# All 24 attention chunks of TensorE in one loop whose code is walked once, empty, ahead of the work

## Chip, cores, metric

One NeuronCore of a Trainium2 chip (trn2) runs the whole program. The metric is the device time of one execution in microseconds; lower is better. Engines are named as in the profile: PE (TensorE matmul), PEld (its weight loads), DVE (VectorE), ACT (ScalarE), POOL (GpSimd), SP (SyncE, which here only issues DMAs).

## What is computed

```python
f = 1.0 / (1.0 + np.exp(-f_logit))                       # q, k, v, f: (4, 8, 768, 48)
for t in range(S):
    state = f[:, :, t, :, None] * state + np.einsum('bhd,bhe->bhde', k[:, :, t], v[:, :, t])
    y[:, :, t] = np.einsum('bhd,bhde->bhe', q[:, :, t], state)
x = y.transpose(0, 2, 1, 3).reshape(3072, 384)
# soft mixture of 8 experts x 4 slots
logits = x @ phi                                          # (3072, 32)
dispatch = softmax(logits, axis=0); combine = softmax(logits, axis=1)
slot_out[e] = relu((dispatch.T @ x)[e] @ w1[e]) @ w2[e]
x = combine @ slot_out
# dense layer
return elu(x @ w_in) @ w_out                              # (384, 2048), (2048, 384)
```

## The kernel before

**Stages.** The attention recurrence is done in 24 chunks of 128 tokens (N = 24; six chunks for each of four batches), from about 12 to 155 us of the span. Then come the softmax over tokens, the two expert layers, and from about 204 us six groups of 512 tokens of the dense layer (`groups`, L280, with a loop of its own over groups 1 to 4).

**One chunk on PE** (`chunk`, L1034): `updates` (k^T v of the two halves, 16 matmuls that the trace shows as 32), `scores` (16, shown as 32), `turn_q` and `turn_k` of the next chunk (4 transposes each), in one chunk of four `slots_by_token` (L1017, 12 matmuls shown as 24) and in one of four `turn_logits` (L1024), `running_sum` of a later pair of chunks (4), `turn_x` (L1012, 3 transposes of the last chunk's output), then `past_values` (16, shown as 32) and `values` (16, shown as 32). Every matmul is issued with a weight load. Between them PE waits on some fourteen semaphores: buffers and results of DVE and ACT.

**Order of the chunks in PE's code.** First comes a part that I call the opening (L1091 to L1106): two running sums and the first `turn_q` and `turn_k`. Chunks 0 to 2 are then written out one by one (HEAD = 3, L1108), chunks 3 to 22 are five trips of a loop over four chunks (L1110, with `hint_back_edge=True`), and chunk 23 is written out again with `last=True` (L1113). In the loop the semaphore counts are worked out in registers, and each wait is followed by `tick` (L298), an increment of a semaphore that nobody waits for. Chunks 0 and 23 and the groups of four that begin before chunk 4 leave out what they do not need: no `turn_x` in chunk 0, no `slots_by_token` in chunk 1, no `turn_logits` in chunk 2, no `turn_q` and `turn_k` in chunk 23, where the transpose of `least` (L1054) stands in their place. Behind the loop come `turn_x` of the last chunk (L1116) and `slots` for four chunks (L1027).

**The other engines** have each chunk written out. ACT: `softplus` (L495) of the forget gates, `scales`, `keep_q`, `keep_k`, `keep_xt`, `keep_lt`. DVE: `clamp`, `trailing_p` (L680, which releases the opening's first matmul by the semaphore `p_low`), `scale`, the state, and the copy of each chunk's output (L765), which goes through two buffers `x_now` for chunks 2 to 21 (`staged`, L303) and from there by POOL (`move_x`, L458) to `x_sb`.

**SP's queue** (L316 to L433) issues all loads in one order written by hand. Gates come in two buffers `f_ring` (384 KB each, by pairs of chunks); q and k in three. Behind chunk 22's `turn_x` (`xt_done`, L371) it issues the rest of one expert matrix and then the last six of 24 blocks of w1 (L378, 512 KB each), w_in, and the w2 matrices, each behind a semaphore of the stage that frees its place.

Of the kernel before, what the change touches and what calls it, by code (L numbers as in the profile page):

```python
# [29 lines left out]
def build(nc, q, k, v, f_logit, phi, w1, w2, w_in, w_out, out):  # L30
# [22 lines left out]
    HEAD = 3  # L53
# [7 lines left out]
    assert C % 2 == 0 and (N - HEAD - 1) % GR == 0 and H * D == DM and E * KC == N and NS == 32 and SUB == PAIR  # L61
# [11 lines left out]
    with ctx:  # L73
# [43 lines left out]
        at = [w1a_at + (N - 2) * F1 * 4]  # L117
        p_lo = [place(f"p_lo{i}", [P, H, 2 * D], F32R, at=at) for i in range(2)]
        ones_later = place("ones_later", [P, 2, 2 * P], at=at)
        assert at[0] <= w1a_at + N * F1 * 4  # L120
# [9 lines left out]
        assert at[0] <= x_at  # L130

# [95 lines left out]
        f_in = [sem(f"f_in{i}") for i in range(2)]  # L227
# [21 lines left out]
        x_moved = sem("x_moved")  # L249
# [52 lines left out]

        staged = range(HEAD - 1, N - 2)  # L303

# [12 lines left out]
        def _(sp):  # L317
            def load_f(m):
                sp.dma_start(f_ring[m % 2][:], f_pairs[m // (C // 2), m % (C // 2)]).then_inc(f_in[m % 2], 16)
# [11 lines left out]
            load(sp, "k", 1)  # L331
            load(sp, "q", 2)
            load(sp, "k", 2)
            sp.wait_ge(p_low, 1)
            load_f(2)
            sp.dma_start(phi_sb[:], phi.rearrange("(c p) s -> p c s", p=P)).then_inc(phi_in, 16)
            sp.wait_ge(p_low, 2)
# [6 lines left out]
            sp.wait_ge(p_low, 3)  # L344
# [6 lines left out]
            for n in range(N):  # L351
                if n % (N // LATE) != N // LATE - 1:
                    i = n - n // (N // LATE)
                    sp.dma_start(w1_sb[:, i, :], w1_rows[i]).then_inc(w1_in, 16)
                if n % 2 == 0 and n + 2 < N:
                    turn_rows(n // 2 + 1)
                if n % 2 == 1 and (n + 5) // 2 + 2 < NP:
                    sp.wait_ge(p_low, (n + 5) // 2 + 1)
                    load_f((n + 5) // 2 + 2)
# [12 lines left out]
            sp.wait_ge(x_moved, N - HEAD - 1)  # L372
            sp.dma_start(w2_sb[1][:, FC1 - FC1 // B:FC1, :], w2_rows[1][:, FC1 - FC1 // B:FC1, :]).then_inc(w2_in[1], 16)
            sp.wait_ge(k_scaled, N)
            for i in range(N - LATE, N):
                if i == N - 2:
# [4 lines left out]
            sp.wait_ge(q_turned, N)  # L381
# [27 lines left out]
            sp.wait_ge(lg_kept, NQ)  # L409
            sp.wait_ge(x_moved, N - HEAD - 1)  # L410
# [26 lines left out]
        def _(pool):  # L437
# [20 lines left out]
            def move_x(n):  # L458
                pool.wait_ge(x_kept, n + 1)
# [15 lines left out]
            pool.wait_ge(zero_ok, 10)  # L475
# [18 lines left out]
        def _(act):  # L494
            def softplus(m):  # L495
                f = flat(f_ring[m % 2])
# [27 lines left out]
            def keep_xt(n):  # L524
                act.wait_ge(xt_done, n + 1)
# [8 lines left out]
            load(act, "v", 1)  # L534
            softplus(0)
# [4 lines left out]
            keep_k(0)  # L540
            scales(2)
            softplus(2)
            scales(3)

            for n in range(N):
# [17 lines left out]
                if n == N - 4:  # L563
                    act.wait_ge(rise_done, N)
                    act.sem_inc(rise_done, 2)
            flag = read_flag(act)
            keep_xt(N - 1)
# [75 lines left out]
        def _(dve):  # L643
# [12 lines left out]
            dve.memset(mx4[:], -3.0e38).then_inc(zero_ok, 1)  # L656
# [4 lines left out]
            dve.memset(state[0][:], 0.0).then_inc(zero_ok, 1)  # L661
# [8 lines left out]
            dve.wait_ge(zero_ok, 10)  # L670
# [4 lines left out]
            def clamp(m):  # L675
                f = flat(f_ring[m % 2])
                dve.wait_ge(f_in[m % 2], 16 * (m // 2 + 1))
                dve.tensor_scalar(f, f, -CLAMP, None, ALU.max).then_inc(clamped, 1)

            def trailing_p(m):  # L680
# [3 lines left out]
                dve.tensor_tensor(flat(p_lo[m % 2]), flat(f_ring[m % 2]), flat(p_hi[m % 2]).bitcast(F32),  # L684
# [14 lines left out]
            def keep_logits(g):  # L699
                dve.wait_ge(lg_done, g + 1)  # L700
                four = ps_lg.rearrange("p (n s) -> p n s", n=GR)
                if g >= 1:
                    dve.wait_ge(mx_kept, g)
# [5 lines left out]
            trailing_p(0)  # L709
            trailing_p(1)  # L710
            scale(0)
            clamp(2)
            scale(1)

            for n in range(N):
# [9 lines left out]
                else:  # L725
                    dve.wait_ge(state_ready, n)
# [25 lines left out]
                if n == N - 1:  # L752
                    dve.wait_ge(least_turned, 1)
                    step(dve.tensor_reduce(least[0:1, 1:2], bank[1][0:1, 0:W], AX.X, ALU.min))
                    dve.tensor_scalar(unsafe[:], least[0:1, 1:2], math.exp(-SAFE), None,
                                      ALU.is_lt).then_inc(flag_ready, 1)
                    flag = read_flag(dve)
                dve.wait_ge(y_done, n + 1)
                x = x_sb[:, n, :]
                if n in staged:  # L760
                    x = x_now[n % 2][:]
                    if n - 2 in staged:
                        dve.wait_ge(xt_done, n - 1)
                        dve.wait_ge(x_moved, n - HEAD)
                dve.tensor_copy(x.rearrange("p (g r d) -> p r g d", g=HP, r=2), ps_y).then_inc(x_kept, 1)  # L765
            keep_logits(NQ - 1)
            dve.wait_ge(x_kept, N)
            dve.wait_ge(lg_kept, NQ)
            dve.wait_ge(mx_kept, NQ)
# [176 lines left out]
        def _(pe):  # L946
# [87 lines left out]
            def chunk(n, r, four, first=False, last=False):  # L1034

                looped = not isinstance(n, int)

                def wait(semaphore, count):
                    pe.wait_ge(semaphore, count)
                    if looped:  # L1040
                        tick(pe)

                if first:
                    wait(q_ready, n + 1)
                wait(k_ready, n + 1)
                if not first:
                    wait(state_ready, n)
# [3 lines left out]
                if last:  # L1051
                    pe.wait_ge(xt_kept, n - 1)
                    pe.wait_ge(least_done, 1)
                    pe.transpose(bank[1][0:1, 0:W], least[0:W, 0:1], ident[0:W, 0:W]).then_inc(least_turned, 1)  # L1054
                else:
                    if looped or n >= 2:
                        wait(xt_kept, n - 1)
                    wait(q_scaled, n + 2)
                    turn_q(r + 1)
                    wait(k_scaled, n + 2)  # L1060
                    turn_k(r + 1)
                if not first:
                    wait(x_kept, n)
                grouped = looped or n > GR
                if r == 1 and grouped:
                    slots_by_token()
                if r == 2 and grouped:
                    wait(lt_kept, four)
                    turn_logits()
                pair = r // 2  # L1070
# [4 lines left out]
                if not last:  # L1075
                    wait(q_ready, n + 2)
                if not first:
                    turn_x(x_now[(r + 1) % 2][:] if looped else x_sb[:, n - 1, :])
                if r == 1 and grouped:
                    wait(lt_kept, four)  # L1080
                if r == 2 and grouped:
                    wait(mx_kept, four)
                    wait(lg_kept, four)
# [7 lines left out]
            pe.wait_ge(ident_ok, 2)  # L1091
            pe.wait_ge(later_ok, 3)
            pe.wait_ge(zero_ok, 10)
            pe.wait_ge(p_low, 1)
            running_sum(0, 0)
            running_sum(1, 0)
            pe.wait_ge(q_scaled, 1)
            turn_q(0)
            pe.wait_ge(k_scaled, 1)
            turn_k(0)  # L1100
            pe.wait_ge(p_low, 2)
            pe.wait_ge(rise_done, 2)
            running_sum(0, 1)
            running_sum(1, 1)
            pe.wait_ge(phi_in, 16)
            pe.wait_ge(select_ok, 1)  # L1106
# [12 lines left out]
            pe.wait_ge(xt_kept, N)  # L1119
# [3 lines left out]
            def general(_):  # L1123
                pe.wait_ge(lg_kept, NQ)
# [13 lines left out]
            pe.wait_ge(x_moved, N - HEAD - 1)  # L1138
# [169 lines left out]
```

## Time and profile before

| | us |
|---|---|
| median of 3 runs | 443.13 (440.9 to 448.28) |
| the profiled execution, its own time | 441.97 |
| its span, first to last instruction | 440.3 |
| mean granted TensorE clock | 0.959 |
| PE busy | 395.7 |
| DVE busy | 293.3 |
| ACT busy | 214.5 |

The span is cut into windows and chains below; what lies outside the span (441.97 against 440.3, so 1.67 us) is taken as unchanged. "issue" in a chain is time in which the engine waited for nothing that the profile shows. "q8 instruction" is a DMA queue that fetches code.

### The profile page before, as it was taken

To read this page: it belongs to the slowest core of one execution; us is meant where nothing else is said; L and a number is where in the kernel's file an instruction comes from. 1 tells how busy PE (TensorE), PEld (TensorE's weight loads), DVE (VectorE), ACT (ScalarE), POOL (GpSimd) and SP (SyncE) were. 2 spreads that over 40 slices of the span, in tenths; PEclk is the share of its full clock that TensorE was granted. 3 is DMA by queue.
4 is the path that set the end of the run, shared out by engine and by line. 5 is a ranking of instruction groups with operands and counts; after the bars stand their busy time and mean duration, and the time that the engine had idled before them with its cause. 6 is when DMAs were issued, how large, how long until landed. Compare 5 with 4: busy or idle time off the path is not lost.

```text
span 440.3 us, 12538 instructions
## 1 busy us (share of the span) xinstructions
PE 395.7 (90%) x5207; PEld 345.6 (79%) x5207; DVE 293.3 (67%) x553; ACT 214.5 (49%) x386; POOL 51.5 (12%) x59
## 2 busy tenths in 40 slices
PE   0778869999999579996999999999999999999995
PEld 0667658788878463343989999999999999999995
DVE  6667548777775126306997777777777777777771
ACT  3766537777643001117645544554554454455441
POOL 2222322223320000006410000000000000000000
PEclk9989989999999758998899999999999999999999
DMA  9669987999978798990000100010010001002002
GB/s 193 133 158 257 256 237 173 286 264 261 276 191 261 272 334 331 342 377 5 1 1 0 46 27 1 1 71 0 0 71 0 0 0 71 0 0 72 1 0 73
DMA packets 101565, 55.54 MB, mean 126 GB/s; under 512 B 90400, under 2 KB 95520, under 8 KB 100640
## 3 DMA queue, kind: packets, MB, share of 16 engines
q1 hardware_dynamic: 76576, 50.44, 39.3%
q10 hardware_dynamic: 24960, 4.72, 5.9%
q8 instruction: 18, 0.29, 0.3%
q14 instruction: 11, 0.09, 0.1%
HBM read 50.38 MB, written 4.72 MB: 125 GB/s over the span
## 4 chain that ended last, share of the span: by engine, by line
PE 82%; DVE 6%; ACT 5%; issue 4%; DVEq 0%
PE xy_bank L1274 7%; PE bank L1275 7%; PE bank L1274 7%; PE xy_bank L1276 7%; PE bank L1276 7%; PE xy_bank L1275 7%; PE xy_bank L1006 5%; PE xy_bank L997 3%; PE bank L958 3%; PE pair_bank L987 3%; PE bank L966 3%; PE bank L1014 2%; PE bank L1252 2%; PE pair_bank L1252 2%; PE bank L971 2%
## 5 line engine op out<-in xcount | busy, mean ns | idle before, releaser
L908 DVE TENSOR_SCALAR g_e<-g_e 128x512 f32<-128x512 f32 x96 | 47.4, 494 | 44.5 <-ACT g_e L613 44.5
L1274 PE MATMUL bank<-w_hi,g_hi 128*128 128x384 f32 x192 | 65.1, 339 | 4.7 <-DVE g_lo L918 4.7
L918 DVE TENSOR_TENSOR g_lo<-g_sb,g_hi 128x512 fp32r<-128x512 f32 x96 | 65.5, 683 | 0.1
L1275 PE MATMUL bank<-w_lo,g_hi 128*128 128x384 f32 x192 | 65.3, 340 | 0.0
L1274 PE MATMUL xy_bank<-w_hi,g_hi 128*128 128x384 f32 x192 | 65.1, 339 | 0.0
L1276 PE MATMUL xy_bank<-w_hi,g_lo 128*128 128x384 f32 x192 | 64.6, 336 | 0.0
L1275 PE MATMUL xy_bank<-w_lo,g_hi 128*128 128x384 f32 x192 | 64.5, 336 | 0.0
L1276 PE MATMUL bank<-w_hi,g_lo 128*128 128x384 f32 x192 | 64.5, 336 | 0.0
L617 ACT ACTIVATE g_hi<-g_sb 128x512 fp32r<-128x512 f32 x96 | 60.0, 625 | 5.6 <-DVE g_sb L913 5.5
L613 ACT ACTIVATE g_e<-bank 128x512 f32<-128x512 f32 x48 | 28.6, 598 | 54.5 <-PE bank L1252 54.5
L613 ACT ACTIVATE g_e<-pair_bank 128x512 f32<-128x512 f32 x48 | 28.7, 597 | 47.7 <-PE pair_bank L1252 47.7
L1274 PEld LDWEIGHTS bank<-w_hi,g_hi 128*128 128x128 f32 x192 | 36.3, 189 | 5.6 <-issue 4.1
L1275 PEld LDWEIGHTS bank<-w_lo,g_hi 128*128 128x128 f32 x192 | 36.3, 189 | 3.8
L1274 PEld LDWEIGHTS xy_bank<-w_hi,g_hi 128*128 128x128 f32 x192 | 36.3, 189 | 1.3 <-DVE o_sb L924 1.3
L1276 PEld LDWEIGHTS bank<-w_hi,g_lo 128*128 128x128 f32 x192 | 36.4, 189 | 0.0
L1275 PEld LDWEIGHTS xy_bank<-w_lo,g_hi 128*128 128x128 f32 x192 | 36.3, 189 | 0.0
L1276 PEld LDWEIGHTS xy_bank<-w_hi,g_lo 128*128 128x128 f32 x192 | 36.3, 189 | 0.0
L913 DVE TENSOR_TENSOR g_sb<-bank,g_e 128x512 f32<-128x512 f32 x48 | 33.2, 692 | 1.7
L913 DVE TENSOR_TENSOR g_sb<-pair_bank,g_e 128x512 f32<-128x512 f32 x48 | 33.2, 692 | 1.6
L469 POOL COPY row<-fall 32x384 f32<-32x384 f32 x24 | 23.7, 989 | 63.4 <-ACT fall L511 43.5
L1006 PE MATMUL xy_bank<-v_ring,a_sb 64*64 64x48 f32 x768 | 28.7, 225 | 0.2 <-issue 0.2
L518 ACT ACTIVATE q_t<-bank 128x512 f32<-128x512 f32 x24 | 14.2, 593 | 27.0 <-PE bank L966 27.0
(167 smaller groups left out, 664.1 us busy)
## 6 DMA issues: line engine op xcount, KB each, us to landing
w_sb<-in_moe_w_dram SPq DMA_DIRECT2D x24, 512.0 KB, 5.7
w_sb<-in_moe_w_dram SPq DMA_DIRECT2D x16, 384.0 KB, 5.9
w_sb<-in_moe_w_dram SPq DMA_DIRECT2D x4, 1536.0 KB, 8.4
f_ring<-in_f_logit_dram SPq DMA_DIRECT2D x12, 384.0 KB, 5.1
v_ring<-in_v_dram ACTq DMA_DIRECT2D x24, 192.0 KB, 4.7
q_ring<-in_q_dram SPq DMA_DIRECT2D x24, 192.0 KB, 5.1
k_ring<-in_k_dram SPq DMA_DIRECT2D x24, 192.0 KB, 5.2
out_dram<-o_sb SPq DMA_DIRECT2D x6, 768.0 KB, 3.5
```

Of the source, the lines that this page charges most:

```text
L469: pool.tensor_copy(row[96:P, :, 0:D, n % 2, :], fall[n % 2][96:P].rearrange("p (g r) d -> p r d g", r=2)).then_inc(row_done, 1)
L518: act.activation(q_t[n % 2][:], ps_q, ACT.Copy).then_inc(q_ready, 1)
L613: act.activation(g_e[fc % DEEP][:], half[fc % DEEP], ACT.Exp).then_inc(exp_done, 1)
L617: act.activation(g_hi[fc % DEEP][:], g_sb[fc % DEEP][:], ACT.Copy).then_inc(hi_done, 1)
L908: dve.tensor_scalar(g_e[r][:], g_e[r][:], -1.0, 0.0, ALU.add, ALU.min).then_inc(low_done, 1)
L913: dve.tensor_tensor(g_sb[r][:], half[r], g_e[r][:], ALU.max).then_inc(g_made, 1)
L918: dve.tensor_tensor(g_lo[r][:], g_sb[r][:], g_hi[r][:].bitcast(F32), ALU.subtract).then_inc(lo_done, 1)
L1006: last = pe.matmul(sub(ps_y, i)[:, par, g, :], sub(a_sb, i)[:, par, g, :], sub(ring["v"][r], i)[:, 2 * g + par, :], start=False, stop=True ...
L1252: pe.matmul(half[fc % DEEP], w_g[:, P * fc:P * fc + P], tokens, start=True, stop=True).then_inc(h_done, 1)
L1274: pe.matmul(o, hi, w_hi[:, fc, :], start=fc == 0, stop=False)
L1275: pe.matmul(o, hi, w_lo[fc // (FC2 // 2)][:, fc % (FC2 // 2), :], start=False, stop=False)
L1276: last = pe.matmul(o, lo, w_hi[:, fc, :], start=False, stop=fc == FC2 - 1)
```

## The change

PE runs all 24 chunks in one loop of six trips over four chunks, without a hint. Around it stands an outer loop of two passes. In pass 0 the inner loop makes one trip in which a branch ahead of each chunk skips it; then the opening runs. In pass 1 the inner loop makes its six trips and the opening is skipped. So that every chunk can be the same code, the first and the last one do what they left out: chunk 0 turns a zeroed `x_now` buffer, chunk 1 and 2 do the products with phi on zeroed `xt_sb` buffers (four memsets on POOL), chunk 23 turns q and k once more, and counts of semaphores move by one (some are raised by a memset or an increment of their own). `least` is turned behind the loop. The gates get a third buffer, so load 2 is issued ahead of q2 and k2, and the order on DVE is clamp(2), trailing_p(1), on ACT softplus(2), scales(2). Chunks 0 to 22 are `staged`, and SP's last loads wait for `xt_done` of N and `x_moved` of N - 1.

```diff
-            def chunk(n, r, four, first=False, last=False):
-
-                looped = not isinstance(n, int)
+            def chunk(four, r):
...
+                n = 4 * four + r
+                pair = r // 2
...
                 def wait(semaphore, count):
                     pe.wait_ge(semaphore, count)
-                    if looped:
-                        tick(pe)
-
-                if first:
-                    wait(q_ready, n + 1)
+                    tick(pe)
+
+                if r == 0:
+                    wait(q_ready, n + 1)
                 wait(k_ready, n + 1)
-                if not first:
-                    wait(state_ready, n)
+                wait(state_ready, n + 1)
                 wait(v_in[r], 16 * four + 16)
                 updates(r)
                 scores(r)
-                if last:
-                    pe.wait_ge(xt_kept, n - 1)
-                    pe.wait_ge(least_done, 1)
-                    pe.transpose(bank[1][0:1, 0:W], least[0:W, 0:1], ident[0:W, 0:W]).then_inc(least_turned, 1)
...
+                wait(xt_kept, n + 1)
+                wait(q_scaled, n + 2)
+                turn_q(r + 1)
+                wait(k_scaled, n + 2)
+                turn_k(r + 1)
+                wait(x_kept, n + 1)
+                if r == 1:
                     slots_by_token()
...
-            for n in range(HEAD):
-                chunk(n, n, 0, first=n == 0)
-            with nc.Fori(0, (N - HEAD - 1) // GR, engines=[pe.engine], hint_back_edge=True) as four:
-                for j in range(HEAD, HEAD + GR):
-                    chunk(4 * four + j, j % GR, four + j // GR)
-            chunk(N - 1, (N - 1) % GR, (N - 1) // GR, last=True)
-            pe.wait_ge(x_kept, N)
-            pe.wait_ge(xt_kept, N - 1)
+            def ahead(_):
+                pe.wait_ge(ident_ok, 2)
+                pe.wait_ge(later_ok, 3)
+                pe.wait_ge(zero_ok, 8)
+                pe.wait_ge(xt_zero, GR)
+                pe.wait_ge(p_low, 1)
+                running_sum(0, 0)
...
+            with pe.Fori(0, 2) as go:
+                with pe.Fori(0, 1 + go * (NQ - 1)) as four:
+                    for r in range(GR):
+                        with pe.If(go != 0):
+                            chunk(four, r)
+                with pe.If(go == 0):
+                    ahead(pe)
+            pe.wait_ge(least_done, 1)
+            pe.transpose(bank[1][0:1, 0:W], least[0:W, 0:1], ident[0:W, 0:W]).then_inc(least_turned, 1)
+            pe.wait_ge(x_kept, N + 1)
+            pe.wait_ge(xt_kept, N + 1)
             turn_x(x_sb[:, N - 1, :])
```

On SP, ACT, DVE and POOL:

```diff
-        staged = range(HEAD - 1, N - 2)
+        staged = range(N - 1)
...
             load_f(1)
             load(sp, "q", 1)
             load(sp, "k", 1)
+            load_f(2)
             load(sp, "q", 2)
             load(sp, "k", 2)
...
-            sp.wait_ge(xt_done, N - 2)
-            sp.wait_ge(x_moved, N - HEAD - 1)
+            sp.wait_ge(xt_done, N)
+            sp.wait_ge(x_moved, N - 1)
...
+            for t in xt_sb:
+                pool.memset(t[:], 0.0).then_inc(xt_zero, 1)
...
             keep_k(0)
+            softplus(2)
             scales(2)
-            softplus(2)
...
-                if n % GR == 1 and n > GR:
-                    keep_lt(n // GR - 1)
-                if n >= 1:
-                    keep_xt(n - 1)
+                if n % GR == 1:
+                    keep_lt(n // GR)
+                keep_xt(n - 1)
...
             trailing_p(0)
+            clamp(2)
             trailing_p(1)
             scale(0)
-            clamp(2)
```

## Rows read from the trace of the kernel before

**Rows 1.** The page: busy time, share of the span and instructions.
```profile
PE 395.7 (90%) x5207; PEld 345.6 (79%) x5207; DVE 293.3 (67%) x553; ACT 214.5 (49%) x386; POOL 51.5 (12%) x59
```
**Rows 2.** Busy time by windows of chunks; columns in the first line.
```profile
core 0: us, PE busy (x) PEld busy (x) DVE busy (x) ACT busy (x) POOL busy (x), PEclk, DMA share, GB/s
...
37.60:43.49 5.89, 4.72 (x143) 3.90 (x144) 4.38 (x9) 5.43 (x10) 0.50 (x1) 1.00 1.08 239
...
55.36:65.47 10.11, 6.53 (x153) 5.30 (x149) 4.55 (x11) 3.21 (x6) 1.86 (x3) 0.83 0.88 237
65.47:85.20 19.73, 19.18 (x615) 16.25 (x619) 15.62 (x35) 14.25 (x28) 6.01 (x9) 1.00 0.99 213
...
104.97:124.39 19.42, 18.75 (x593) 15.75 (x581) 14.60 (x32) 13.68 (x27) 5.53 (x8) 1.00 1.06 269
124.39:143.30 18.91, 18.91 (x611) 16.07 (x615) 11.56 (x28) 8.12 (x17) 3.77 (x6) 1.00 0.75 217
143.30:154.98 11.68, 6.34 (x139) 4.97 (x130) 2.01 (x7) 0.49 (x1) 0.00 (x0) 0.71 0.76 283
```
**Rows 3.** Chain that ended last, PE's idle pieces, 42 to 66 us.
```profile
42.79 0.71 issue
...
51.75 1.74 issue
...
56.35 3.07 issue
...
64.96 0.51 issue
```
**Rows 4.** The same windows view, from one wait for code to the next.
```profile
53.49:59.42 5.93, 2.85 (x124) 2.61 (x125) 0.56 (x1) 2.02 (x5) 2.21 (x3) 1.00 1.05 278
```
**Rows 5.** DMA queues, 26 to 58 us: packets, MB, share.
```profile
q8 instruction: 7, 0.11, 1.6%
```
**Rows 6.** DMA queues, 57 to 146.5 us, from the second on.
```profile
q10 hardware_dynamic: 16640, 3.15, 19.8%
q14 instruction: 5, 0.04, 0.1%
```
**Rows 7.** DMA queues, all of them, 277 to 409 us.
```profile
q1 hardware_dynamic: 2112, 3.15, 6.6%
q14 instruction: 1, 0.01, 0.0%
```
**Rows 8.** Chain, steady chunks and one back edge, 112 to 125 us.
```profile
112.01 0.48 PE bank L1014 x3
...
113.10 0.88 PE xy_bank L1006 x30
113.97 0.03 PE pair_bank L979 x2
...
115.90 0.79 PE xy_bank L1020 x24
...
123.86 0.53 issue
```
**Rows 9.** Chain, loop exit and what follows, 143 to 162 us.
```profile
143.72 5.30 issue
...
155.59 0.90 PE bank L1014 x3
156.50 4.98 PE xy_bank L1029 x24
```
**Rows 10.** Windows view, start of the span and load stream.
```profile
0.00:12.30 12.30, 0.00 (x0) 0.00 (x0) 8.15 (x17) 4.85 (x6) 2.27 (x11) 1.00 1.05 192
150.00:198.00 48.00, 43.88 (x422) 22.27 (x415) 15.82 (x38) 6.67 (x14) 0.00 (x0) 0.81 0.89 328
```
**Rows 11.** Timeline: PE's first instructions, and SP's late loads of w1.
```profile
12.37 0.69 PE L958 MATMUL bank<-p_hi,later 64*128 64x384 f32 x2 [12.37 <-DVE p_lo L684]
...
142.22 10.09 SPq L378 DMA_DIRECT2D w_sb<-in_moe_w_dram  x6
```

More of the change, by code:

```diff
@@ L52, in build @@
     VR = 4
-    HEAD = 3
     DEEP = 4
@@ L60, in build @@
     C_BANK = (0, 1, 1, 2, 1, 3)
-    assert C % 2 == 0 and (N - HEAD - 1) % GR == 0 and H * D == DM and E * KC == N and NS == 32 and SUB == PAIR
+    assert C % 2 == 0 and N % GR == 0 and H * D == DM and E * KC == N and NS == 32 and SUB == PAIR
     x_dram = nc.dram_tensor("x_dram", [B * S, DM], F32, kind="Internal").ap()
@@ L116, in build @@
         w1_sb = place("w1_sb", [P, E * KC, F1], at=[w1a_at])
[L117 to L120, printed above, removed]
         at = [w_in_at]
@@ L130, in build @@
         assert at[0] <= x_at
+        at = [w1a_at + (N - 3) * F1 * 4]
+        f_ring += [place("f_ring2", [P, H, 2 * D], at=at)]
+        p_lo = [place(f"p_lo{i}", [P, H, 2 * D], F32R, at=at) for i in range(2)]
+        ones_later = place("ones_later", [P, 2, 2 * P], at=at)
+        assert at[0] <= w1a_at + N * F1 * 4
         at = [att_at]
@@ L224, in sem @@
             return ctx.enter_context(nc.semaphore(name))
-        f_in = [sem(f"f_in{i}") for i in range(2)]
+        f_in = [sem(f"f_in{i}") for i in range(RING)]
         q_in = [sem(f"q_in{i}") for i in range(RING)]
@@ L356, in _ @@
                     turn_rows(n // 2 + 1)
-                if n % 2 == 1 and (n + 5) // 2 + 2 < NP:
-                    sp.wait_ge(p_low, (n + 5) // 2 + 1)
-                    load_f((n + 5) // 2 + 2)
+                if n % 2 == 1 and (n + 3) // 2 + 3 < NP:
+                    sp.wait_ge(p_low, (n + 3) // 2 + 1)
+                    load_f((n + 3) // 2 + 3)
                 if n + 5 < N:
@@ L474, in _ @@
             pool.wait_ge(ident_ok, 2)
-            pool.wait_ge(zero_ok, 10)
+            pool.wait_ge(zero_ok, 8)
+            pool.wait_ge(mask_ok, 2)
+            for t in xt_sb:
+                pool.memset(t[:], 0.0).then_inc(xt_zero, 1)
+            pool.wait_ge(xt_zero, GR)
             for n in range(N):
@@ L751, in _ @@
                     dve.sem_inc(p_low, 2)
[L752 to L757, printed above, removed]
+                if n == N - 2:
+                    dve.wait_ge(q_scaled, N)
+                    dve.wait_ge(k_scaled, N)
+                    dve.sem_inc(q_scaled, 1)
+                    dve.sem_inc(k_scaled, 1)
                 dve.wait_ge(y_done, n + 1)
@@ L761, in _ @@
                     x = x_now[n % 2][:]
-                    if n - 2 in staged:
-                        dve.wait_ge(xt_done, n - 1)
-                        dve.wait_ge(x_moved, n - HEAD)
+                    if n >= 1:
+                        dve.wait_ge(xt_done, n)
+                    if n >= 2:
+                        dve.wait_ge(x_moved, n - 1)
                 dve.tensor_copy(x.rearrange("p (g r d) -> p r g d", g=HP, r=2), ps_y).then_inc(x_kept, 1)
+            dve.wait_ge(least_turned, 1)
+            step(dve.tensor_reduce(least[0:1, 1:2], bank[1][0:1, 0:W], AX.X, ALU.min))
+            dve.tensor_scalar(unsafe[:], least[0:1, 1:2], math.exp(-SAFE), None, ALU.is_lt).then_inc(flag_ready, 1)
             keep_logits(NQ - 1)
-            dve.wait_ge(x_kept, N)
-            dve.wait_ge(lg_kept, NQ)
-            dve.wait_ge(mx_kept, NQ)
+            flag = read_flag(dve)
+            dve.wait_ge(x_kept, N + 1)
+            dve.wait_ge(lg_kept, NQ + 1)
+            dve.wait_ge(mx_kept, NQ + 1)
             step(dve.tensor_reduce(mx[:], mx4[:].rearrange("p n s -> p s n"), AX.X, ALU.max))
@@ L1050, in chunk @@
                 scores(r)
-                if last:
-                    pe.wait_ge(xt_kept, n - 1)
-                    pe.wait_ge(least_done, 1)
-                    pe.transpose(bank[1][0:1, 0:W], least[0:W, 0:1], ident[0:W, 0:W]).then_inc(least_turned, 1)
[L1055 to L1065, printed above, removed]
+                wait(xt_kept, n + 1)
[5 more added lines that the diff above has]
+                if r == 1:
                     slots_by_token()
-                if r == 2 and grouped:
-                    wait(lt_kept, four)
+                if r == 2:
+                    wait(lt_kept, four + 1)
                     turn_logits()
-                pair = r // 2
                 if r % 2 == 0:
@@ L1074, in chunk @@
                 running_sum(r % 2, pair)
[L1075 to L1083, printed above, removed]
+                wait(q_ready, n + 2)
+                turn_x(x_now[(r + 1) % 2][:])
+                if r == 1:
+                    wait(lt_kept, four + 1)
+                if r == 2:
+                    wait(mx_kept, four + 1)
+                    wait(lg_kept, four + 1)
                 wait(middle_ready, n + 1)
@@ L1089, in chunk @@
                 values(r, 1)
[L1091 to L1106, printed above, removed]
-            for n in range(HEAD):
-                chunk(n, n, 0, first=n == 0)
-            with nc.Fori(0, (N - HEAD - 1) // GR, engines=[pe.engine], hint_back_edge=True) as four:
-                for j in range(HEAD, HEAD + GR):
-                    chunk(4 * four + j, j % GR, four + j // GR)
-            chunk(N - 1, (N - 1) % GR, (N - 1) // GR, last=True)
-            pe.wait_ge(x_kept, N)
-            pe.wait_ge(xt_kept, N - 1)
+            def ahead(_):
[5 more added lines that the diff above has]
+                running_sum(0, 0)
+                running_sum(1, 0)
+                pe.wait_ge(q_scaled, 1)
+                turn_q(0)
+                pe.wait_ge(k_scaled, 1)
+                turn_k(0)
+                pe.wait_ge(p_low, 2)
+                pe.wait_ge(rise_done, 2)
+                running_sum(0, 1)
+                running_sum(1, 1)
+                pe.wait_ge(phi_in, 16)
+                pe.wait_ge(select_ok, 1)
+            with pe.Fori(0, 2) as go:
[9 more added lines that the diff above has]
+            pe.wait_ge(xt_kept, N + 1)
             turn_x(x_sb[:, N - 1, :])
```

58 lines of the change are left out of this document (31 added, 27 removed).

## Prediction

> **What bounds the kernel now.** I read the page first, then the windows by chunks, then the chain of waits, and last the DMA queues. The page says that PE is busy for 90% of the span and DVE for 67% [rows 1]: a time saved on PE's own stream moves the end, most others do not. The windows say where PE is not at its pace. Three trips of the loop (four chunks each) take 58.92 us between the first and the last of their windows, 19.64 each; the four chunks after the last back edge take 18.91, with PE busy throughout. Against that the first trip, 37.60 to 65.47 us, takes 27.87, and chunk 23 alone takes 11.68, where four chunks at pace are 4.73 each [rows 2]. These two places lose 8.2 and 7.0 us.
>
> The chain says with what: idle pieces of PE of 0.71, 1.74 and 3.07 us in the first trip, and one of 5.30 us behind the loop's exit, all under "issue", with no semaphore behind them [rows 3, 9]. The DMA queues say what they are. Between 26 and 58 us queue q8 brings 7 packets, 0.11 MB together, so 16 KB each [rows 5]; from 57 to 146.5 us, in which the loop makes its other four trips, it brings none [rows 6]. And from the end of one wait to the end of the next, PE does 125 weight loads and 124 matmuls [rows 4]; with the semaphore instructions among them that is about 256 instructions, and one packet would be 64 bytes for each. I read q8 as PE's code, in blocks of 256 instructions, each of which costs a wait as long as the DMA queues are full (share 1.0 and more in these windows [rows 2, 4]); a chunk of some 300 instructions is 1.2 blocks, the loop's body five to six. Once in, the six blocks stay.
>
> After each long idle piece the granted clock is down: 0.83 in the window of the 3.07 us wait, 0.71 in that of chunk 23 [rows 2], that is, part of the window at 1.2 instead of 2.4 GHz. The tail behind the loop runs at the lower level too: its three transposes take 0.90 us where the same in a steady chunk take 0.48 [rows 8, 9].
>
> **The change, part by part.** I sum against the profiled execution's 441.97 us (1.67 outside its span), which lies 1.16 under the median shown.
>
> *A, the empty pass, +4.3.* In pass 0 PE jumps from chunk to chunk, 300 instructions at a time, at a moment when it has nothing else to do: its first matmul starts at 12.37 us, released by DVE [rows 11]. Two blocks must be there at the start, since q8 brings none before 26 us. The others, three of which are landed upon or waited for one after the other (the next block is being fetched while one is entered, so some of the five come for nothing), are waits with no work ahead of them to cover them. And the DMA queues are as full as later: share 1.05 up to 12.30 us [rows 10]. I price each at the longest wait seen, 5.30 [rows 9]: 3 x 5.30 + 0.8 = 16.7 us until the opening starts, 4.3 behind 12.37. From below: 3.07 each [rows 3] gives 10.0, hidden by the wait for DVE, so 0. From above: five in sequence, 27.3, so +14.9. I take the value near the longest row, as nothing covers these waits. What is shifted there is a chain (PE, ACT's exponentials, DVE's scaling, PE) and passes on whole. The third gate buffer, the order of SP's first loads and POOL's four memsets lie inside that wait: cost 0; if the cover is gone (opening at 12.4 us), gate load 2 landing ahead of trailing_p(1) could cost 1.
>
> *B, work added to chunks 0 to 2, +1.7.* One `turn_x` in chunk 0, where PE still runs at the lower level (0.90 [rows 9]), one `slots_by_token` in chunk 1 (0.79 [rows 8]), one transpose. From 1.3 (all at 2.4 GHz) to 2.6 (all at 1.2).
>
> *C, control, +5.1.* At the border of two chunks PE's queue is nearly empty: the last matmuls of L1006 end at 113.98 and the first of L979 starts at 113.97 [rows 8], so three waits just fit. A back edge, which is a register step, a branch and a hint, leaves 0.53 us of idle time [rows 8]. The change puts a branch, and most likely one or two register steps of its own, ahead of every chunk: below 0 is excluded, 0 if all of it fits under L1006, 0.53 each at most. I take 0.20, as a branch that isn't taken should be a part of the back edge and the border has no slack left: 23 x 0.20 = 4.6. To that comes a fifth back edge, 0.5 (there were four). Bounds 0 to 12.7.
>
> The Trainium skill ("Advanced Engine Details and Errata", Control Flow Timing) gives about 108 ns for a compare-and-branch; with that alone C would be 23 x 0.108 + 0.5 = 3.0, an estimate from that page.
>
> *D, first trip at pace, -8.2.* No block is fetched in pass 1, so no wait and no fall of the clock: 27.87 becomes 19.64 [rows 2]. It can't give more, as the pace is set by PE's own work; it gives nothing of it where blocks are not kept.
>
> *E, chunk 23 at pace, -7.0.* It is in the loop, its code has run five times: 11.68 becomes 4.73 [rows 2], with its new transposes of q and k in it. Its other transposition moves behind the loop, beside DVE's copy: 0.
>
> *F, the tail at 2.4 GHz, -2.9.* Without the 5.30 us hole the clock should not have fallen: `turn_x` 0.90 to 0.48, and `slots` 4.98 to half of it, 2.49 [rows 8, 9]. Nothing beyond that: behind `slots` come short steps between DVE and PE in which PE is idle, and the clock may fall there. Bounds 0 to -4.
>
> *G, SP, +0.7.* SP's last loads of w1 now wait for the `turn_x` of chunk 23 and not of chunk 22, one chunk (4.7 us) later than 142.22 [rows 11] in terms of the chunks. Behind them stands a stream at 328 GB/s with the DMA engines busy for 0.89 of 48 us [rows 10]; its idle tenth, 5.3 us, can take up that shift, but now E and F bring PE's needs 10 us forward. I take 0.7, from 0 to 4.7.
>
> Sum: 4.3 + 1.7 + 5.1 - 8.2 - 7.0 - 2.9 + 0.7 = -6.3, so 435.7 for an execution like the profiled one, and 436.8 with the 1.16 by which that one lies under the median.
>
> **Rivals.**
> 1. *Empty pass and branches cost nothing.* A = 0 instead of 4.3 and C = 1.0 instead of 5.1, so 8.4 us less: 428.4. For it: a 16 KB packet is small, and only 3 of the 7 waits of rows 5 were long. Against: the share of 1.05 at the start.
> 2. *Long empty pass.* Four or five blocks strictly in sequence, A = 12: 444.5. For it: the jumps leap over blocks, so a fetch of the next block is often the wrong one. Against: it needs 5 us for each.
> 3. *It doesn't do what it says at one end.* The block behind the loop is missing at the exit, as before, or the blocks fetched in pass 0 are gone in pass 1. Before, the hint may be what kept that block from being fetched; if it was the loop itself, a wait of 5.30 comes back in the tail and F is lost: 436.8 + 5.3 + 2.9 = 445.0.
> 4. *Slower: each trip fetches again.* The loop now has a little more code, no hint, and a branch ahead of each chunk. If one of its blocks is missing at each back edge, PE waits five times as at the exit: 5 x 5.30 = 26.5, so 463.3. It decides as soon as two of five back edges wait. Against it: the loop of four trips with a hint [rows 6], and the loop over the groups, which has none and in 132 us fetches no block either [rows 7].
>
> The rule that speaks for the fourth stands in the Trainium skill ("Runtime: NRT & Kernel Launch", Instruction fetch mechanics): a taken branch whose target isn't in the current window of two blocks forces a fetch before execution goes on. By it the back edge over five blocks would wait each time; this trace disagrees for PE, as q8 is silent over four such back edges [rows 6]. The same section gives PE room for 2048 instructions, eight blocks, and the new loop with the opening, six blocks by my count, would fit.
>
> **How the numbers follow.** Forecast 0.54, rival 1 0.20, rival 2 0.12, rival 3 0.08, rival 4 0.06. The forecast's own range is 431 to 443. With the rivals: below 428.5 lie about 10 in 100 (half of rival 1), above 448 another 10 (rival 4 and the upper side of 2 and 3). Two per cent of 443.13, about what a measurement of this kernel tells from no change, is 434.3 below and 452.0 above. Faster by more: rival 1 and a quarter of the forecast, 0.20 + 0.13 = 0.33. Slower by more: rival 4 and a part of 2 and 3, 0.10. Within: 0.57.
>
> **What would show it.** A: PE's first matmul at 15 to 19 us instead of 12.37, and q8 packets before it. B and C: four chunks at pace take 19.7 to 20.5 us, with idle pieces of 0.1 to 0.3 us under "issue" ahead of L979 in each chunk; idle there of 0.05 would be rival 1. D: no q8 packet and no "issue" piece over 0.7 us from the first chunk to the last. E: chunk 23 under 5.5 us. F: a granted clock of 1.0 through L1029, whose 24 matmuls then take 2.5 us. G: L1196 or ACT's L594 waiting for DMA would be the loads come late. I am wrong if q8 brings blocks within the loop, if the first matmul starts before 12.5 or after 23 us, or if the tail behind the loop has again a hole of several us.

## The result, and the profile after

Over 20 runs of each on the same chips the changed kernel takes 438.01 us (436.9 to 439.67) and the kernel before 442.63 (438.49 to 450.47). The ratio is 0.9941, interval 0.9915 to 0.9966: 2.6 us less. It takes in only runs within 1.5% of their kernel's fastest, all 20 after and 12 of 20 before, while the medians take in all and differ by 4.6. In the two profiled executions the difference is 3.66, from 441.97 to 438.31 (span 436.6): that of before lies 1.4 above what the ratio implies for it (438.01 / 0.9941 = 440.6), that of after 0.3 above its median. The sums below are of these two executions. The forecast was 6.3 less.

The page after the change, first line of busy times:

```profile
PE 394.1 (90%) x5243; PEld 342.5 (78%) x5243; DVE 293.1 (67%) x554; ACT 215.3 (49%) x388; POOL 53.7 (12%) x66
```

PE does 36 matmuls more than before and is busy for 1.6 us less [rows 1]; its mean granted clock is 0.978, where it was 0.959. The windows by chunks, with the columns of [rows 2]: the wait for the empty pass, the opening, chunks 0 to 2, 3 to 6, 7 to 18, 19 to 22, chunk 23, and `turn_x` with `slots`:

```profile
0.00:16.60 16.60, 0.00 (x0) 0.00 (x0) 10.07 (x20) 6.34 (x7) 4.17 (x15) 1.00 0.85 174
...
23.31:44.46 21.15, 17.66 (x457) 14.93 (x455) 11.41 (x25) 12.46 (x24) 6.95 (x6) 0.84 0.84 198
44.46:64.87 20.41, 19.52 (x597) 16.31 (x598) 15.06 (x33) 13.86 (x27) 5.78 (x8) 1.00 1.09 249
64.87:127.92 63.05, 58.59 (x1792) 48.94 (x1792) 45.26 (x101) 43.15 (x81) 16.39 (x24) 1.00 1.03 244
127.92:148.22 20.30, 19.48 (x598) 16.31 (x598) 11.94 (x29) 8.12 (x17) 3.73 (x6) 1.00 0.66 198
148.22:152.90 4.68, 4.64 (x143) 3.88 (x144) 1.71 (x5) 0.49 (x1) 0.51 (x1) 1.00 0.13 20
152.90:156.70 3.80, 3.40 (x28) 3.11 (x28) 0.87 (x4) 0.49 (x1) 0.00 (x0) 1.00 0.97 364
```

The reader is to see two things. The holes are gone: chunks 3 to 6 take 20.41 where the first trip took 27.87, chunk 23 takes 4.68 for 11.68, and the granted clock there, 0.83 and 0.71 before [rows 2], is 1.00 (in chunks 0 to 2 it is still 0.84). And the middle, which was at pace before, is slower: twelve chunks in 63.05 us for 58.92.

The timeline of PE gives the price at the start, with [rows 11] to compare: the first matmul stands behind "issue", no longer behind DVE.

```profile
16.66 0.69 PE L971 MATMUL bank<-p_hi,later 64*128 64x384 f32 x2 [16.66 <-issue]
```

The DMA queues say that the code comes in the empty pass: from 0 to 20 us (first three lines) q8 brings five packets, and from 20 to 160 us (the other three), with all six trips, it isn't listed.

```profile
q1 hardware_dynamic: 10800, 2.80, 65.7%
q10 hardware_dynamic: 2080, 0.39, 10.9%
q8 instruction: 5, 0.08, 1.8%
...
q1 hardware_dynamic: 58271, 27.51, 75.2%
q10 hardware_dynamic: 22880, 4.33, 16.1%
q14 instruction: 7, 0.06, 0.2%
```

The chain that ended last, from inside the fourth chunk of a trip over the back edge into the next trip, then the tail:

```profile
84.91 0.55 DVE k_nat L706
85.47 0.48 DVE f_ring L688
...
85.97 0.85 ACT f_ring L503
...
86.84 0.85 ACT p_hi L507
...
87.72 0.38 ACT f_ring L509
88.10 0.37 issue
88.47 0.59 ACT q_t L523
89.06 0.14 issue
89.19 0.52 PE bank L1027 x3
...
90.32 0.93 PE xy_bank L1019 x32
91.26 0.66 issue
...
152.90 0.57 DVE x_sb L774
...
153.51 0.55 PE bank L1027 x3
154.06 2.61 PE xy_bank L1042 x24
```

Three things are to be seen in it. `clamp` (DVE, L688), the three exponential steps of `softplus` (ACT) and `keep_q` (L523) stand on the chain inside a trip, and PE waits for `q_t` behind them. They stood on the chain of before too:

```profile
86.31 0.76 ACT f_ring L504
87.06 0.59 ACT q_t L518
87.65 0.14 issue
87.79 0.52 PE bank L1014 x3
```

But there PE itself was idle for only 0.15 us ahead of the three transposes at 87.79, in the chunk that began right behind the back edge; now it is idle for 0.69 ahead of those at 89.19, and the back edge comes after them. Second, the back edge, together with the branch that follows it, costs 0.66 where the back edge alone cost 0.53 [rows 8]. Third, the tail runs at the upper clock: three transposes 0.55 and `slots` 2.61, where [rows 9] have 0.90 and 4.98.

### The profile page after: what moved, and what is told of

Read it like the earlier page. It is cut to its first block, busy times and chain, and to the rows that moved or that the text cites. A ratio compares the mean times of both kernels' runs of the same rounds, so it can differ in the third digit from the quotient of the medians.

```text
span 436.6 us, 12773 instructions
## 1 busy us (share of the span) xinstructions
PE 394.1 (90%) x5243; PEld 342.5 (78%) x5243; DVE 293.1 (67%) x554; ACT 215.3 (49%) x388; POOL 53.7 (12%) x66
## 4 chain that ended last, share of the span: by engine, by line
PE 79%; DVE 6%; DMA 5%; ACT 4%; issue 3%; SPq 3%; DVEq 0%
PE xy_bank L1281 7%; PE bank L1282 7%; PE bank L1281 7%; PE bank L1283 7%; PE xy_bank L1283 7%; PE xy_bank L1282 7%; PE xy_bank L1019 5%; DMA w_sb<-in_moe_w_dram 3%; PE bank L971 3%; PE xy_bank L1010 3%; PE bank L979 3%; PE pair_bank L992 3%; PE bank L1027 3%; PE pair_bank L1000 2%; PE bank L1259 2%
## 5 line engine op out<-in xcount | busy, mean ns | idle before, releaser
L971 PE MATMUL bank<-p_hi,later 64*128 64x384 f32 x56 | 13.3, 470 | 20.1 <-issue 16.7
L1019 PE MATMUL xy_bank<-v_ring,a_sb 64*64 64x48 f32 x768 | 27.5, 222 | 0.0
```

The source lines that it names most:

```text
L971: last = pe.matmul(ps_l[to].rearrange("p (h d) -> p h d", h=H), sub(later, to)[:, j, P * to:P * to + P], sub(p, to)[:, j], start=j == 0 an ...
L1019: last = pe.matmul(sub(ps_y, i)[:, par, g, :], sub(a_sb, i)[:, par, g, :], sub(ring["v"][r], i)[:, 2 * g + par, :], start=False, stop=True ...
```

## Experiments

Each was run beside the kernel before on the same chip; the ratio is to that.

**A loop with no empty pass and no branch.** Which part of the change brings the gain, and what do the pass and its branches cost?

```diff
-            with pe.Fori(0, 2) as go:
-                with pe.Fori(0, 1 + go * (NQ - 1)) as four:
-                    for r in range(GR):
-                        with pe.If(go != 0):
-                            chunk(four, r)
-                with pe.If(go == 0):
-                    ahead(pe)
+            ahead(pe)
+            with pe.Fori(0, NQ) as four:
+                for r in range(GR):
+                    chunk(four, r)
```

> The opening stands ahead of one loop of six trips; no outer loop, no branch ahead of a chunk, no hint. Theory (the branches and the register steps behind them sit at borders where PE has no work queued, and the back edge now stands where nothing covers it): the first matmul is back at 12.4 us, the branches' 0.2 us per chunk are gone, so a trip takes about 20.3 us instead of 21.0; code is fetched while chunks 0 to 3 run and costs at most 1 us there. In sum about 7 us less than the changed kernel, so 431. Rival (the waits with their increments, now in all 24 chunks, are what costs, not the branches): a trip stays at 20.8 to 21.0 and only the start is won, 434. Second rival (the empty pass is what keeps PE from waiting for code): idle pieces of 1 to 3 us come back in the first trip and eat the 4.3 of the start, 436 or more.

Measured: 435.11 (433.34 to 435.92), ratio 0.9847 (0.9791 to 0.9903), profiled 433.39. The expected 431 was missed. The first matmul starts at 12.89, chunk 0 at 19.53. Its windows of chunks 0 to 2 and of one trip in the middle, then two pieces of its chain:

```profile
19.53:42.55 23.02, 17.65 (x453) 14.89 (x452) 11.40 (x24) 14.04 (x26) 6.93 (x6) 0.85 0.84 198
...
89.49:109.86 20.37, 18.94 (x597) 15.98 (x598) 15.59 (x35) 14.42 (x28) 5.46 (x8) 1.00 1.07 243
```
```profile
40.16 1.76 issue
...
46.23 0.63 issue
```

The trip takes 20.37, as the theory had it, against 21.02 with four branches. But waits for code are back in chunks 2 and 3, as the second rival had it, though the time lies between its 436 and the theory's 431. The pass costs 3.8 us at the start: chunk 0 starts at 23.31 with it and at 19.53 here. Chunk 8 starts at 70.90 with it and at 69.18 here, 1.7 later. So 2.1 us are won back by then, and with them the price of eight branches, 1.3 to 2.1 us by the trips shown here and below. On its own the pass about pays for itself. What loses is the branches: of the 4.9 us between the two profiled executions, 3.2 come behind that point, where PE waits for code in neither, 2.6 of them in four trips.

**One branch around the whole inner loop** instead of one for each chunk, so that the pass leaps over the body at once.

```diff
-                with pe.Fori(0, 1 + go * (NQ - 1)) as four:
-                    for r in range(GR):
-                        with pe.If(go != 0):
+                with pe.If(go != 0):
+                    with pe.Fori(0, NQ) as four:
+                        for r in range(GR):
                             chunk(four, r)
```

> As the changed kernel, but one branch around the whole inner loop instead of one ahead of each chunk, so that pass 0 lands once, on the block of the opening. Theory: one wait for code of 4 to 5 us, ending near 7 us, under the wait for DVE; first matmul at 12.4; trips of 20.3 us; the blocks between are fetched while chunks 0 to 2 run, for less than 1 us. About 431, within 1 us of the plain loop. Rival (the empty pass pays because it brings in every block): waits of 1 us and more in chunks 1 to 3, 434 or more.

Measured: 434.45 (431.27 to 439.12), 0.9808 (0.9743 to 0.9873), profiled 435.77. The first matmul started at 12.89, but `turn_q` then waited 2.39 us for DVE, which had itself waited for a load of the gates, and waits for code of 1.16 and 0.77 came in chunks 2 and 3. The expected 431 was missed; the rival's 434 fits.

**The kernel before without the hint.** One keyword is taken out. This tells whether the hint, or the loop as such, kept the block behind the exit away (my third rival left that open).

```diff
-            with nc.Fori(0, (N - HEAD - 1) // GR, engines=[pe.engine], hint_back_edge=True) as four:
+            with nc.Fori(0, (N - HEAD - 1) // GR, engines=[pe.engine]) as four:
```

> The kernel before with the hint taken off its loop, nothing else. Theory (the hint sends the fetch of the next block back to the loop's head, so the block behind the loop is missing at the exit): without it the idle piece of 5.3 us in chunk 23 is gone and the clock does not fall there, so about 10 us less than before, 431 to 433, and q8 brings one more block in the first trip. Rival (the loop itself keeps the block away): chunk 23 keeps its hole, and the time is that of before within 1 us.

Measured: 432.58 (429.6 to 434.19), 0.9782 (0.972 to 0.9844), profiled 432.44. Its chain at the loop's exit and in the tail, with [rows 9] to compare:

```profile
143.69 0.32 PE pair_bank L979 x25
144.02 0.52 PE pair_bank L987 x31
144.54 0.06 issue
144.60 0.26 PE bank L1054
...
148.08 0.55 PE bank L1014 x3
148.62 2.61 PE xy_bank L1029 x24
```

The hole of 5.30 is 0.06, and the tail has the upper clock. The DMA queues from 57 to 142 us show the block that was missing, fetched within the loop (at 63.4 us), where [rows 6] have no q8:

```profile
q14 instruction: 5, 0.04, 0.2%
q8 instruction: 1, 0.02, 0.1%
```

A trip takes 19.75, for 19.72 with the hint, and a back edge leaves PE 0.43 idle without it and 0.53 with it, so the hint saved nothing here that shows. Its price was the hole and the clock behind it, 9.5 us between the profiled executions. That is as much as the change gains at the same two places, 9.7.

**The hint in the plain loop.** If the hint withholds the block behind the loop, it should do so here too.

```diff
-            with pe.Fori(0, NQ) as four:
+            with pe.Fori(0, NQ, hint_back_edge=True) as four:
```

> The plain loop of six trips with the hint put back on its back edge. Theory (with the hint the block behind the loop isn't fetched while the loop runs): q8 fetches that block only at the exit, behind chunk 23, and PE stands in the tail for 3 to 5 us with a fall of the clock; about 4 us more than the plain loop's 435. Each back edge leaves 0.1 us more of idle time. Rival (what kept the block away before was the written-out chunk behind the loop, not the hint): no idle piece in the tail beyond the short ones, 435.

Measured: 434.15 (432.55 to 435.89), 0.986 (0.9808 to 0.9913). From 148 to 158 us, behind the exit, the DMA queues have

```profile
q8 instruction: 1, 0.02, 0.6%
```

and from 46 to 148 none, while without the hint that packet comes within the loop, at 69.2 us. So the mechanism holds. The price that I expected of it does not: no hole follows, and the time is that of the plain loop. The trace's records of PE's branches and of q8's packets show why. In both kernels with the hint the packet starts 3.9 us behind the branch that leaves the loop (147.24 to 151.13 here, 142.81 to 146.74 in the kernel before). Here PE has work until 151.64 and the block is in at about 152. In the kernel before PE had only the 32 weight loads and 32 matmuls of L979, and stood from 143.72 on.

**Where do the 1.3 us of a trip come from?** DVE did `clamp` of the next pair of chunks at the head of an even chunk, and ACT's `softplus` follows it ahead of `keep_q`. The clamp is moved to the end of the odd chunk before:

```diff
-                if n % 2 == 0 and n + 6 < N:
-                    clamp((n + 6) // 2)
+                if n == 0:
+                    clamp(3)
...
+                if n % 2 == 1 and n + 7 < N:
+                    clamp((n + 7) // 2)
```

> The changed kernel with DVE's clamp of a pair of gates moved from the even chunk to the end of the odd one before (the third gate buffer allows it). Theory (in the fourth chunk of each trip PE waits 0.7 us for q_t, which ACT makes only behind the three gate passes that DVE's clamp released): that wait goes in four or five trips, 3 us less than the changed kernel, 435. Rival (the chain of the gates is only carried along, PE's own stream sets the trip): no difference, trips stay at 21.0.

Measured: 436.14 (434.57 to 437.93), 0.9876 (0.9819 to 0.9933). The wait for `q_t` is gone, and a trip takes 0.72 less:

```profile
91.09:111.39 20.30, 19.48 (x597) 16.30 (x598) 15.26 (x34) 14.49 (x27) 5.98 (x8) 1.00 1.06 242
```

The same edit in the plain loop leaves only PE's own work and one back edge:

> The plain loop of six trips (no outer loop, no branch per chunk, no hint) with DVE's clamp one chunk earlier. Theory (PE's wait of 0.95 us for q_t in the fourth chunk of the plain loop's trips is the chain of the gates): the wait goes, a trip takes 19.4 us instead of 20.3, so about 3.8 us less than the plain loop, 431. Rival (the gates' chain meets another engine next, ACT's or DVE's own pace): half of it, 433.

Measured: 432.15 (429.25 to 433.89), 0.9799 (0.9744 to 0.9854). The trip:

```profile
89.67:108.95 19.28, 18.83 (x597) 15.95 (x598) 15.16 (x35) 14.48 (x28) 5.92 (x9) 1.00 1.22 268
```

From 20.30 to 19.28 is what four branches with their register steps cost: 1.02, or 0.26 for each chunk.

**The branch doubled.** A second, identical branch stands inside the first, with the early clamp.

```diff
                         with pe.If(go != 0):
-                            chunk(four, r)
+                            with pe.If(go != 0):
+                                chunk(four, r)
```

> The changed kernel with the early clamp, and a second branch of the same condition inside the first, ahead of each chunk. Theory (a branch that isn't taken costs its full issue time at the border of two chunks, 0.12 to 0.13 us, as PE has no work queued there): a trip of four chunks goes from 20.3 to 20.8 us, the kernel by 3 us, to 439; if anything the first pass gets four short branches more. Rival (the border's cost is the register steps behind the branch, and the branch itself is free): trips stay at 20.3, 436.

Measured: 438.18 (437.16 to 439.81), 0.9943 (0.9906 to 0.998). The trip:

```profile
91.74:112.55 20.81, 19.49 (x598) 16.30 (x598) 15.34 (x34) 14.49 (x27) 5.97 (x8) 1.00 1.04 226
```

0.51 more for four more branches, so 0.13 for one, as expected; the other half of the 0.26 is put down to the register steps that come with a branch, by difference, as no run has these alone. The Trainium skill ("Advanced Engine Details and Errata", Control Flow Timing) gives 108 ns for a compare-and-branch, which the 0.13 bears out; by that figure alone the four branches of a trip would be 0.43, an estimate from that page, where 1.02 were measured.

**Two branches for each trip**, around two chunks each, with the early clamp. This should halve the cost of the branches and shorten the empty pass.

```diff
-                    for r in range(GR):
+                    for r in (0, 2):
                         with pe.If(go != 0):
                             chunk(four, r)
+                            chunk(four, r + 1)
```

> The changed kernel with the early clamp, and one branch around each two chunks instead of around each, so pass 0 lands twice. Theory (each landing costs one wait for code of 4 to 5 us with nothing to cover it, each branch with its register steps 0.25 us per trip): opening at 10 to 11 us, hidden by the wait for DVE, first matmul at 12.9; trips of 19.8 us instead of 20.3; one block is missing in pass 1 and costs up to 1 us. 431, as the plain loop with the early clamp. Rival (it is the total of the code that sets the length of the empty pass, not the landings): first matmul at 16.5, 434.

Measured: 436.46 (434.47 to 440.05), 0.9907 (0.9875 to 0.994). The trip of 19.76 is 0.54 shorter for two branches fewer, as expected, and the first matmul starts at 13.71, near the 12.9. But the 431 was missed: the time is that of four branches. The timeline of its start says where it went, first for PE and then for DVE:

```profile
19.32 1.11 PE L981 MATMUL bank<-ident,q_nat 128*128 128x128 f32 x4 [3.96 <-DVE q_nat L702]
...
16.27 1.02 DVE L688 TENSOR_SCALAR f_ring<-f_ring 128x768 f32<-128x768 f32 x1 [2.71 <-DMA f_ring<-in_f_logit_dram]
```

DVE waits for gate load 2 in `clamp(2)`, ahead of `scale(0)`, and `turn_q` waits for that. Chunk 0 starts at 22.80, hardly before the 23.31 of the change. And pass 1 waits for code again, as in the plain loop: q8 brings three more blocks after the pass, and PE is idle for 1.57 us in chunk 2, where up to 1 was expected.

**The same with clamp(2) behind scale(0)**, on DVE, to take that load out of the way:

```diff
-            clamp(2)
             trailing_p(1)
             scale(0)
+            clamp(2)
```

> The kernel with two branches per trip and the early clamp, with clamp(2) put back behind trailing_p(1) and scale(0) at DVE's start, as in the kernel before. Theory (with the empty pass short, the third gate load, which DVE now waits for ahead of trailing_p(1), sets the start): the idle piece of 4.0 us ahead of the first turn_q falls to the 1.2 us of the kernel before, chunk 0 starts at 20 instead of 22.8 us, 2 to 3 us less: 434. Rival (the late landing of the gates is the DMA queues' own, whatever DVE's order): chunk 0 starts at 22 us or later, 436.

Measured: 435.5 (433.6 to 439.17), 0.9831 (0.9774 to 0.9889). `turn_q` still waits 2.13, as another gate load, for pair 1, lands late too (DVE waits 3.11 for it; 3.01 in the run above), and chunk 0 starts at 21.34, between the theory's 20 and the rival's 22 or more. So the order on DVE was a part of it, and why the gates land late is open. A wait for code of 1.65 us comes in chunk 3 here.

**The early clamp in the kernel before**, without the hint, with the third gate buffer and the order of loads that it needs:

> The kernel before without the hint, with the third gate buffer, its order of loads, and the early clamp. Theory (in the kernel before, the back edge stands between the third and the fourth chunk of a group, in the shadow of the gates' chain, so taking the chain away bares it): the trips gain only 0.2 to 0.3 us each, to 19.4, about 1 us less than without the hint alone: 431 to 432. Rival (PE also waits for the gates there, hidden in other pieces): 0.9 us a trip, 429.

Measured: 432.69 (432.04 to 437.31), 0.9815 (0.9768 to 0.9863); a trip 19.37 for 19.75. The profiled execution was the slowest of its runs, 4.6 above the median, and its trace shows waits for code of 3.87, 0.96 and 0.79 us with 10.2 us of lower clock. That such waits differ between executions of one kernel fits this, but only one execution of it was traced.

**The changed kernel once more**, as a measure of the spread between chips:

> The changed kernel itself, beside the others on this chip: 438 by all theories, its trips of 21.0 us with idle pieces of 0.66 at the back edge and 0.69 ahead of turn_x in the fourth chunk.

Measured: 438.23 (436.06 to 439.27), 0.9939 (0.9905 to 0.9974), profiled 437.11. Its trips take 21.03, but its chunks 0 to 2 only 19.99 for 21.15.

## Why the prediction was right and where it was wrong

The direction, the bound and most terms came out; the gain fell short: of the forecast 6.3 us there came 3.7 between the profiled executions and 2.6 by the ratio. The terms, in the profiled executions:

| term | forecast | measured |
|---|---|---|
| A, empty pass | +4.3 | +4.3 (12.37 to 16.66) |
| B, added work | +1.7 | +1.7 |
| C, control | +5.1 | +7.1 |
| D, first trip | -8.2 | -8.2 |
| E, chunk 23 | -7.0 | -7.0 |
| F, tail | -2.9 | -2.7 |
| G and the rest | +0.7 | +1.1 |
| sum | -6.3 | -3.7 |

*A* was right in its size: the trace's records of PE's branches have three landings that waited 4.5, 5.2 and 4.4 us. Rivals 1 and 2 fall with it. *B* is `turn_x` 0.83, `slots_by_token` 0.79 and one transpose 0.11; the other 0.84 of chunks 0 to 2 is put down to control, but in the second traced execution of the same kernel these chunks take 1.2 less, so this part is not sure. *D*: 27.87 to 20.41 is 7.46, and that trip bears 0.74 of C as well. *E* and *F* are read straight from the windows and the chain.

*C is the step that failed*: a mis-sized term. Its parts are 0.84 in chunks 0 to 2, 0.74 in 3 to 6, 4.13 in 7 to 18 and 1.39 in 19 to 22. What is sure of it is the trip in the middle: 19.64 and four branches of 0.20 would be 20.4, and it takes 21.02 (21.03 in the second execution). I had taken 0.20 for each branch, where it costs 0.26 when nothing covers it, and the fifth back edge at 0.5, as though the others stayed where they were. They moved. Before, the back edge lay between the third and the fourth chunk of a group, on a stretch where PE had to wait for DVE's clamp and ACT's softplus anyway; now it lies between the fourth and the first, and the wait for `q_t` comes on top of it. Plain loop and early clamp take this apart: the moved edge with the wait makes 19.72 into 20.37, 0.65 a trip, and the four branches make that 21.02, another 0.65, as a part of them lies under that wait; without it they cost 1.02. Five trips of 0.65 and six of 0.65 are 7.2, against the 7.1 measured (6.1 with the chunks 0 to 2 and the trips of the second traced execution). That the early clamp gives 1.09 in the plain loop and 0.38 in the kernel before shows that the shadow of this chain was what differed. The traces agree: PE's own wait for `q_t` grew from 0.15 to 0.69 us, by about one back edge. The edge alone, moved in the kernel before, was not tried.

The sign that I had set for C missed too. Instead of idle pieces of 0.1 to 0.3 us ahead of each chunk there is 0.04, which was to mean rival 1, and yet the trip is longer:

```profile
136.98 0.93 PE xy_bank L1019 x32
137.91 0.04 issue
137.95 0.57 PE pair_bank L992 x30
```

Before, the matmuls of the next chunk ran among the last ones of this chunk: L1006 and L979 together took 1.25 us from 113.10 [rows 8] to the end of this piece.

```profile
114.03 0.32 PE pair_bank L979 x27
```

Now the two groups come one behind the other and take 1.54. What a branch takes away is this overlap, and the trace counts it as busy time (19.48 in a trip with branches and early clamp, 18.83 in the plain loop with early clamp), not as idle.

*The rest*, +1.1 for my +0.7: 0.4 stands where DVE reads a flag behind the tail, and 0.3 is of the kind that G named, by its sign. PE is idle for 0.30 us at L1203 (L1196 before), until a load of w2 has landed, and for 0.26 in the second traced execution of this kernel; the kernel before has no such wait. For the remaining 0.4 no single place is shown.

The other part of the miss is the base. I summed against one execution of before that lay 1.16 below the median shown and lies 1.4 above what the ratio implies. That takes another 1.1 from the gain (3.7 to 2.6). The wide spread of before, 438.5 to 450.5, against 436.9 to 439.7 after, would fit waits for code that vary between executions, which the loop no longer has; no run shows that by itself.

*Rival 3* doesn't hold for this change, but its question was the one worth asking: the hint it was, not the loop. With that the change splits. Leaving out the hint is worth 9.5. All the rest (the pass, the branches, the added work, D's gain) comes to +6.0 by the terms above: 4.3 + 1.7 + 7.1 - 8.2 + 1.1. The kernel before with one keyword less (432.58, ratio 0.9782) is 1.2% faster than the change (438.01, ratio 0.9941) by medians, 1.6% by the ratios. *Rival 4* fell: q8 is silent over all back edges. The rule behind it (the Trainium skill, "Runtime: NRT & Kernel Launch", Instruction fetch mechanics: a taken branch beyond the current window of two blocks forces a fetch) does not hold on PE here in any of these loops: once their code was in, no trip waited for a block. That page's room for 2048 instructions, eight blocks, agrees with a loop and an opening of some six blocks that stay.

## What to carry to other kernels

Look for a hole under "issue" right behind a loop's exit, with the clock down after it: take the hint off the back edge before anything is rebuilt, as here that one keyword was worth more than the whole restructuring. An empty pass over a loop's code moves the waits for it to the start, where no work covers them; it cost 3.8 here and won back about as much, and the branches that it needs made it a loss. When a back edge or a branch is placed, look at the stretch of the other engines' chain beside it: in the shadow of a wait it was cheap, out of it the edge cost 0.65 a trip and each branch 0.26. And look for its price in lost overlap as well as in idle pieces.

## What was not expected of the hardware

- The hint on the back edge keeps the block behind the loop from being fetched until the exit (151.1 us with it, 69.2 without, in the same plain loop). The fetch then starts 3.9 us behind the exit. It cost 5.3 us and the clock where PE had 64 instructions left of its block, nothing that shows in the plain loop, where it had work for longer. No run shows a gain at the edges (a trip of 19.72 with the hint, 19.75 without).
- A branch that isn't taken is 0.13 us of PE's time, 0.26 with what comes with it on a loop's register, mostly as lost overlap of the matmuls on its two sides. A back edge leaves 0.43 to 0.53 us idle, 0.66 to 0.70 with a branch right behind it.
- A landing on a missing block waited 4.4 to 5.2 us in the change with a DMA share of 0.87 to 1.06 meanwhile, though a packet of q8 itself took only 1.0 to 1.3 us.
- With one leap instead of four the first matmul comes 3.8 us earlier than in the change, but chunk 0 only 2.6; with two leaps 3.0 and 0.5. The gate loads land late: `clamp` of the second pair starts at 10.74 with one leap, 12.13 with two, 11.22 in the change, and at 9.84 in the plain loop, which fetches no code there. Whether the fetches of code and those loads are in each other's way was not tried.
